# A constant table of 97 rows loaded as 96 rows and one, in a stage of its own, and the order of stages planned anew

### What does this kernel compute?

```python
# attention, per batch and head: a pooled softmax attention and a banded one
out_up    = repeat(sm_attn(mean4(q), mean4(k), mean4(v)), 4)      # pooled by 4 along the sequence
out_local = softmax(where(|i - j| < 4, q @ k.T / 8, -1e9)) @ v
x = (out_up + out_local) as (4, 576, 512)
# transform and first feed-forward
u  = x + real(fft(fft(x, axis=1), axis=2))
un = (u - mean(u)) / sqrt(var(u) + 1e-6)
x  = u + relu(un @ w_ch1) @ w_ch2                                 # 512 -> 2048 -> 512
# second feed-forward, gated
h  = relu(x @ w_in)                                               # 512 -> 1024
c  = 3-tap convolution of h along the sequence, one filter for each feature
out = (h * sigmoid(c)) @ w_out
```

### What does the change do?

The load of trigs is cut into rows 0 to 95 and row 96, the semaphore count that its reader waits for is raised to match, and the load of both transform tables is taken out of the stage load_c.1 (which now loads the convolution's weights alone) and becomes load_c.2. PLAN is another order of the same stages; the counts of the warm stages differ too (68 products before, 81 after).

```diff
-                else:
-                    sp.dma_start(cwr[:], cw_v).then_inc(cw_in, 16)
+                elif i == 1:
+                    sp.dma_start(cwr[:], cw_v).then_inc(cw_in, 16)
+                else:
                     sp.dma_start(trigd[:], trigd_d).then_inc(trig_in, 16)
-                    sp.dma_start(trigs[:], trigs_d).then_inc(trig_in, 16)
+                    sp.dma_start(trigs[0:96], trigs_d[0:96]).then_inc(trig_in, 16)
+                    sp.dma_start(trigs[96:97], trigs_d[96:97]).then_inc(trig_in, 16)
...
                 if r == 0 and kind == 0:
-                    pe.wait_ge(trig_in, 32)
+                    pe.wait_ge(trig_in, 48)
```

The beginning of PLAN, before and after:

```diff
-    load_q.0 load_k.0 load_c.0 load_c.1 warm.15.0 flip_q.0.0 flip_q.0.1 keep_q.0.0 keep_q.0.1 load_q.1 warm.1.0
-    flip_k.0.0 pool_q.0 flip_k.0.1 keep_k.0.0 keep_k.0.1 load_k.1 pool_k.0 warm.4.0 score.0.0 load_vw.0 score.0.1
-    mask.0.0 top_l.0.0 mask.0.1 exp_l.0.0.0 top_l.0.1 exp_l.0.0.1 load_vw.1 top_d.0.0 top_d.0.1 exp_d.0.0.0
-    exp_d.0.0.1 exp_d.0.1.0 warm.15.0 flip_q.1.0 invert.0.0 exp_d.0.1.1 flip_q.1.1 norm_l.0.0 keep_q.1.0 keep_q.1.1
-    flip_k.1.0 exp_l.0.1.0 pool_q.1 flip_k.1.1 keep_k.1.0 load_q.2 keep_k.1.1 exp_l.0.1.1 pool_k.1 warm.1.0 flip_p.0.0
-    load_k.2 score.1.0 keep_p0.0.0 keep_p1.0.0 invert.0.1 score.1.1 load_vg.0 norm_d.0 mask.1.0 load_w2.0.0 mask.1.1
-    norm_l.0.1 load_w2.0.1 top_l.1.0 load_w2.0.2 warm.5.0 flip_p.0.1 top_l.1.1 exp_l.1.0.0 load_w2.0.3 keep_p0.0.1
-    load_w1.0.0 top_d.1.0 keep_p1.0.1 load_w1.0.1 warm.3.0 flip_pd.0 top_d.1.1 exp_d.1.0.0 load_w1.0.2 pool_v.0
-    keep_pd.0 load_w1.0.3 exp_d.1.0.1 warm.2.0 flip_q.2.0 flip_q.2.1 keep_q.2.0 keep_q.2.1 load_q.3 flip_k.2.0
+    load_q.0 load_c.0 load_k.0 load_vg.0 load_vw.0 warm.15.0 flip_q.0.0 flip_q.0.1 keep_q.0.0 keep_q.0.1 pool_q.0
+    warm.5.0 flip_k.0.0 flip_k.0.1 keep_k.0.0 load_q.1 keep_k.0.1 pool_v.0 pool_k.0 load_k.1 warm.4.0 score.0.0
+    score.0.1 load_vw.1 top_d.0.0 mask.0.0 top_l.0.0 exp_d.0.0.0 exp_d.0.0.1 top_d.0.1 exp_l.0.0.0 mask.0.1
+    exp_l.0.0.1 top_l.0.1 load_vg.1 warm.12.0 flip_q.1.0 load_c.1 exp_l.0.1.0 invert.0.0 flip_q.1.1 norm_l.0.0
+    load_q.2 keep_q.1.0 keep_q.1.1 warm.3.0 flip_k.1.0 exp_d.0.1.0 pool_q.1 load_c.2 flip_k.1.1 keep_k.1.0 exp_d.0.1.1
+    keep_k.1.1 exp_l.0.1.1 pool_k.1 warm.1.0 flip_p.0.0 invert.0.1 load_k.2 score.1.0 keep_p1.0.0 keep_p0.0.0 norm_d.0
+    score.1.1 top_d.1.0 load_w2.0.0 norm_l.0.1 mask.1.0 load_w2.0.1 top_d.1.1 exp_d.1.0.0 load_w1.0.0 warm.3.0
+    flip_p.0.1 exp_d.1.0.1 top_l.1.0 load_w1.0.1 keep_p1.0.1 keep_p0.0.1 pool_v.1 load_w1.0.2 exp_l.1.0.0 mask.1.1
+    warm.2.0 flip_pd.0 load_w1.0.3 top_l.1.1 exp_d.1.1.0 load_w2.0.2 exp_d.1.1.1 load_w2.0.3 keep_pd.0 load_vg.2
...
```

More of the change, by code:

```diff
@@ L89 @@
[L89 to L138, removed]
@@ L139 @@
-    seq.1.3.1 expand.1.5 keep_qs.1.3 mix.1.3 mix_p.1.3 score.8.0 relu.1.5 split.1.5 contract.1.4 mask.8.0 top_l.8.0
-    expand.1.6 top_d.8.0 exp_l.8.0.0 contract.1.5 exp_d.8.0.0 exp_d.8.0.1 relu.1.6 exp_l.8.0.1 score.8.1 split.1.6
-    expand.1.7 top_d.8.1 round_u.2.0 round_u.2.1 low_u.2.0 round_u.2.2 low_u.2.1 contract.1.6 round_u.2.3 low_u.2.2
-    keep_q.9.0 low_u.2.3 keep_q.9.1 invert.8.0 relu.1.7 flip_k.9.0 norm_l.8.0 split.1.7 flip_k.9.1 mask.8.1 expand.2.0
-    load_k.10 pool_q.9 top_l.8.1 exp_d.8.1.0 exp_d.8.1.1 keep_k.9.0 contract.1.7 relu.2.0 keep_k.9.1 exp_l.8.1.0
@@ L144 @@
-    split.2.0 pool_k.9 flip_p.8.0 exp_l.8.1.1 keep_acc.1 score.9.0 keep_p1.8.0 invert.8.1 expand.2.1 store_acc.1
-    keep_p0.8.0 norm_d.8 mask.9.0 norm_l.8.1 top_l.9.0 contract.2.0 relu.2.1 split.2.1 exp_l.9.0.0 top_d.9.0
-    expand.2.2 exp_l.9.0.1 flip_p.8.1 relu.2.2 exp_d.9.0.0 split.2.2 contract.2.1 exp_d.9.0.1 keep_p0.8.1 keep_p1.8.1
-    invert.9.0 norm_l.9.0 expand.2.3 score.9.1 relu.2.3 split.2.3 flip_pd.8 mask.9.1 contract.2.2 keep_pd.8 top_l.9.1
-    top_d.9.1 exp_l.9.1.0 flip_q.10.0 flip_q.10.1 keep_q.10.0 pooled.8 load_q.11 keep_q.10.1 flip_k.10.0 keep_up.8
@@ L149 @@
-    pool_v.10 exp_l.9.1.1 flip_k.10.1 keep_k.10.0 weigh.8.0 keep_k.10.1 load_k.11 exp_d.9.1.0 flip_p.9.0 join.8.0
-    exp_d.9.1.1 pool_k.10 pool_q.10 weigh.8.1 load_vg.11 keep_p1.9.0 expand.2.4 join.8.1 load_vw.10 invert.9.1
-    keep_p0.9.0 norm_l.9.1 score.10.0 relu.2.4 split.2.4 norm_d.9 flip_p.9.1 mask.10.0 contract.2.3 fold.8 keep_p1.9.1
-    top_d.10.0 top_l.10.0 exp_d.10.0.0 keep_p0.9.1 expand.2.5 exp_l.10.0.0 contract.2.4 relu.2.5 exp_d.10.0.1
-    split.2.5 exp_l.10.0.1 score.10.1 expand.2.6 mask.10.1 top_l.10.1 flip_pd.9 relu.2.6 exp_l.10.1.0 split.2.6
@@ L159 @@
-    keep_p1.10.1 load_vw.11 keep_p0.10.1 exp_l.11.0.0 join.9.1 top_d.11.0 fold.9 contract.2.7 exp_d.11.0.0
-    exp_l.11.0.1 flip_pd.10 keep_acc.2 exp_d.11.0.1 keep_pd.10 score.11.1 invert.11.0 store_acc.2 relu.3.0 norm_l.11.0
-    flip_q.12.0 top_d.11.1 flip_q.12.1 keep_q.12.0 mask.11.1 pooled.10 keep_q.12.1 load_q.13 flip_k.12.0 top_l.11.1
-    pool_q.12 exp_d.11.1.0 flip_k.12.1 keep_up.10 split.3.0 exp_d.11.1.1 weigh.10.0 load_k.13 pool_v.12 keep_k.12.0
-    exp_l.11.1.0 expand.3.1 join.10.0 keep_k.12.1 exp_l.11.1.1 pool_k.12 flip_p.11.0 load_vg.13 relu.3.1 weigh.10.1
@@ L169 @@
-    keep_sin.2.1 feat.2.2.1 keep_cos.2.2 seq.2.0.0 keep_sin.2.2 turn.2.0 turn.2.1 seq.2.0.1 seq.2.1.0 keep_qs.2.0
-    mix.2.0 expand.3.5 seq.2.1.1 relu.3.5 split.3.5 seq.2.2.0 keep_qs.2.1 mix.2.1 contract.3.4 seq.2.2.1 seq.2.3.0
-    keep_qs.2.2 mix.2.2 expand.3.6 mix_p.2.2 seq.2.3.1 relu.3.6 split.3.6 contract.3.5 keep_qs.2.3 mix.2.3 mix_p.2.3
-    score.12.0 expand.3.7 top_d.12.0 round_u.4.0 mask.12.0 round_u.4.1 round_u.4.2 contract.3.6 top_l.12.0 round_u.4.3
-    relu.3.7 low_u.4.0 exp_d.12.0.0 low_u.4.1 exp_d.12.0.1 low_u.4.2 exp_l.12.0.0 score.12.1 low_u.4.3 split.3.7
@@ L174 @@
-    exp_l.12.0.1 expand.4.0 mask.12.1 top_l.12.1 keep_q.13.0 keep_q.13.1 flip_k.13.0 invert.12.0 relu.4.0 norm_l.12.0
-    flip_k.13.1 exp_l.12.1.0 keep_k.13.0 contract.3.7 keep_k.13.1 load_k.14 pool_k.13 pool_q.13 exp_l.12.1.1
-    top_d.12.1 flip_p.12.0 split.4.0 exp_d.12.1.0 expand.4.1 keep_p0.12.0 keep_p1.12.0 exp_d.12.1.1 keep_acc.3
-    score.13.0 relu.4.1 invert.12.1 store_acc.3 split.4.1 norm_d.12 contract.4.0 top_d.13.0 mask.13.0 norm_l.12.1
-    expand.4.2 top_l.13.0 exp_d.13.0.0 exp_d.13.0.1 exp_l.13.0.0 flip_p.12.1 score.13.1 keep_p0.12.1 keep_p1.12.1
@@ L184 @@
-    keep_p0.13.1 keep_p1.13.1 mask.14.0 top_l.14.0 exp_d.14.0.0 flip_pd.13 exp_d.14.0.1 keep_pd.13 score.14.1
-    exp_l.14.0.0 flip_q.15.0 mask.14.1 pooled.13 top_d.14.1 flip_q.15.1 keep_up.13 pool_v.15 keep_q.15.0 top_l.14.1
-    weigh.13.0 keep_q.15.1 flip_k.15.0 exp_d.14.1.0 join.13.0 flip_k.15.1 exp_d.14.1.1 keep_k.15.0 weigh.13.1
-    exp_l.14.0.1 keep_k.15.1 pool_q.15 expand.4.4 join.13.1 load_vw.15 exp_l.14.1.0 invert.14.0 fold.13 pool_k.15
-    contract.4.3 relu.4.4 exp_l.14.1.1 split.4.4 score.15.0 invert.14.1 expand.4.5 norm_l.14.0 mask.15.0 top_d.15.0
@@ L189 @@
-    norm_l.14.1 flip_p.14.0 top_l.15.0 exp_d.15.0.0 relu.4.5 contract.4.4 norm_d.14 exp_d.15.0.1 keep_p0.14.0
-    split.4.5 keep_p1.14.0 exp_l.15.0.0 score.15.1 exp_l.15.0.1 flip_p.14.1 mask.15.1 expand.4.6 keep_p1.14.1
-    invert.15.0 keep_p0.14.1 norm_l.15.0 top_d.15.1 flip_pd.14 top_l.15.1 relu.4.6 exp_d.15.1.0 contract.4.5 split.4.6
-    exp_l.15.1.0 keep_pd.14 expand.4.7 round_u.5.0 round_u.5.1 low_u.5.0 round_u.5.2 low_u.5.1 flip_p.15.0 round_u.5.3
-    low_u.5.2 relu.4.7 low_u.5.3 pooled.14 exp_d.15.1.1 split.4.7 exp_l.15.1.1 contract.4.6 keep_up.14 invert.15.1
@@ new lines @@
+    pool_k.2 flip_p.1.0 invert.1.1 score.2.0 keep_p1.1.0 keep_p0.1.0 norm_l.1.1 join.0.0 score.2.1 mask.2.0 norm_d.1
+    flip_p.1.1 top_l.2.0 weigh.0.1 mask.2.1 exp_l.2.0.0 pool_v.2 load_vw.2 keep_p0.1.1 join.0.1 keep_p1.1.1 top_l.2.1
+    exp_l.2.0.1 warm.3.0 flip_pd.1 top_d.2.0 fold.0 keep_pd.1 top_d.2.1 warm.2.0 flip_cw exp_l.2.1.0 flip_q.3.0
+    keep_cw flip_q.3.1 pooled.1 keep_q.3.0 load_q.4 keep_q.3.1 flip_k.3.0 exp_l.2.1.1 pool_q.3 flip_k.3.1 keep_k.3.0
+    load_vg.3 wmeans.0.0 keep_k.3.1 exp_d.2.0.0 pool_k.3 load_k.4 exp_d.2.0.1 exp_d.2.1.0 invert.2.0 exp_d.2.1.1
@@ new lines @@
+    norm_l.2.0 keep_up.1 invert.2.1 norm_d.2 weigh.1.0 centre_w1.0.0 flip_p.2.0 norm_l.2.1 join.1.0 score.3.0
+    keep_p1.2.0 keep_p0.2.0 round_w1.0.0 pool_v.3 centre_w1.0.1 score.3.1 weigh.1.1 mask.3.0 round_w1.0.1 flip_p.2.1
+    load_vw.3 low_w1.0.0 top_l.3.0 wmeans.0.1 keep_p1.2.1 join.1.1 exp_l.3.0.0 top_d.3.0 top_d.3.1 exp_d.3.0.0 fold.1
+    keep_p0.2.1 exp_l.3.0.1 mask.3.1 exp_d.3.0.1 top_l.3.1 load_vg.4 flip_pd.2 exp_d.3.1.0 invert.3.0 exp_d.3.1.1
+    centre_w1.0.2 keep_pd.2 norm_l.3.0 exp_l.3.1.0 flip_q.4.0 centre_w1.0.3 flip_q.4.1 low_w1.0.1 pooled.2 keep_q.4.0
@@ new lines @@
+    load_q.5 keep_q.4.1 flip_k.4.0 keep_up.2 exp_l.3.1.1 flip_k.4.1 keep_k.4.0 weigh.2.0 keep_k.4.1 load_k.5 pool_q.4
+    pool_k.4 round_w1.0.2 flip_p.3.0 invert.3.1 keep_p1.3.0 keep_p0.3.0 score.4.0 norm_l.3.1 round_w1.0.3 join.2.0
```

(68 more changed lines are left out.)

99 lines of the change are left out of this document (55 added, 44 removed).

### Where does the old version spend its time?

How to read it: one execution, slowest core, us unless ns; L and a number is a source line. 1 busy time by engine, 2 the same in 40 slices (tenths; PEclk the granted TensorE clock), 3 DMA queues, 4 the chain that set the end, 5 groups by cost and what they waited for, 6 DMA issues and landing times.

```text
span 912.5 us, 17440 instructions
## 1 busy us (share of the span) xinstructions
PE 863.9 (95%) x6858; PEld 798.1 (87%) x6858; DVE 478.7 (52%) x889; ACT 335.5 (37%) x1040; POOL 263.8 (29%) x272
## 2 busy tenths in 40 slices
...
GB/s 93 225 148 75 60 54 54 117 1 66 65 100 32 63 43 85 32 116 24 24 24 215 29 30 29 30 29 31 29 31 1 1 52 1 1 52 0 52 0 52
DMA packets 75476, 49.41 MB, mean 54 GB/s; under 512 B 59185, under 2 KB 64585, under 8 KB 75402
## 3 DMA queue, kind: packets, MB, share of 16 engines
...
## 4 chain that ended last, share of the span: by engine, by line
PE 81%; DVE 7%; SPq 5%; ACT 3%; issue 2%; POOL 1%; DMA 1%; ACTq 0%; DVEq 0%; POOLq 0%
PE banks L741 21%; PE banks L758 20%; PE banks L857 12%; PE banks L842 10%; PE banks L699 3%; PE banks L672 3%; PE banks L648 2%; PE banks L589 2%; SPq L466 2%; PE banks L611 1%; PE banks L570 1%; PE banks L714 1%; SPq L471 1%; PE banks L728 1%; SPq L480 1%
## 5 line engine op out<-in xcount | busy, mean ns | idle before, releaser
L1196 DVE SCALAR_TENSOR_TENSOR hL<-banks,hH 128x256 fp32r<-128x256 f32 x144 | 60.8, 422 | 197.8 <-ACT hH L956 197.3
L956 ACT ACTIVATE hH<-banks 128x256 fp32r<-128x256 f32 x144 | 55.1, 383 | 253.8 <-PE banks L741 253.5
L741 PE MATMUL banks<-unH,w1aH 128*128 128x256 f32 x288 | 86.0, 299 | 3.6 <-DVE hL L1196 3.5
L1483 POOL TENSOR_TENSOR astage<-astage,rstd_bc 128x1024 f32<-128x1024 f32 x9 | 21.5, 2392 | 228.2 <-DVE astage L1326 228.2
L758 PE MATMUL banks<-hH,w2aH 128*128 128x256 f32 x288 | 84.8, 294 | 0.0
L741 PE MATMUL banks<-unH,w1bH 128*128 128x256 f32 x288 | 82.3, 286 | 0.0
L758 PE MATMUL banks<-hH,w2bH 128*128 128x256 f32 x288 | 82.1, 285 | 0.0
L741 PE MATMUL banks<-unL,w1bH 128*128 128x256 f32 x288 | 82.1, 285 | 0.0
L741 PE MATMUL banks<-unH,w1bL 128*128 128x256 f32 x288 | 82.1, 285 | 0.0
L758 PE MATMUL banks<-hL,w2bH 128*128 128x256 f32 x288 | 82.1, 285 | 0.0
L758 PE MATMUL banks<-hH,w2bL 128*128 128x256 f32 x288 | 82.0, 285 | 0.0
...
## 6 DMA issues: line engine op xcount, KB each, us to landing
...
```

The lines of the kernel that those rows point to most:

```text
L741: last = nc.tensor.matmul(bank[0][:, 0:CT], w[wp][:, t, P * m:P * m + P], (unH, unL)[xp][:, t, :], start=(t == 0 and i == 0), stop=(t == P ...
L956: nc.scalar.activation(hH[:, m % 2, :], bank[0][:, 0:CT], ACT.Relu).then_inc(hH_ok, 1)
L1196: nc.vector.scalar_tensor_tensor(hL[:, m % 2, :], bank[0][:, 0:CT], 0.0, hH[:, m % 2, :].bitcast(F32), ALU.max, ALU.subtract).then_inc(hL_ ...
L1483: nc.gpsimd.tensor_tensor(astage[:], astage[:], rstd_bc[:].unsqueeze(1).to_broadcast([P, PB, CT]), ALU.mult).then_inc(scaled, 1)
```

### What were the times without the change?

| | before |
|---|---|
| median of 3 runs (lowest to highest) | 915.1 us (914.88 to 916.21) |
| the profiled execution | 914.35 us, its span 912.5 us |
| PE busy in the span | 863.9 us (95%) |
| DVE, ACT, POOL busy | 478.7, 335.5, 263.8 us |
| mean granted TensorE clock | 0.966 of full speed |
| 0 to 100 us: PE busy, granted clock in steps of 20 us | 75.5 us; 0.94, 0.63, 0.88, 0.67, 0.77 |
| granted clock, 16 to 20, 20 to 32, 32 to 36 us | 0.70, 0.50, 0.67 |
| 100 to 450 us: PE idle | 12.2 us of 350 |
| 475 to 485 us: PE idle | 5.4 us of 10 |

### What did the forecast say?

The prediction took TensorE as busy nearly always from about 100 us, and the head before it as bound by loads. Its terms, 11 + 2 + 2 - 1 - 1, were given as 13 to 14 us: 915.1 - 13.6 = 901.5 us, between 894 and 908.

### Faster or slower?

The edit saved 2.7% of the run time.

The kernel after took 890.6 us (median of 4 runs, 888.97 to 893.16), the kernel before 915.1 us on the same chips: a ratio of 0.9732, with a 95% interval of 0.9704 to 0.976. The profiled execution took 889.25 us, its span is 887.4 us, 25.1 us shorter than before.

A forecast was written before the change was run, and what follows sets the result against it.

The forecast's parts named there:

- the first cause: In the head, the 438.0 KB trigs load of 97 rows seems to pass one DMA engine, taking some 17 us.
- 11 + 2 + 2 - 1 - 1: Whole kernel: stillness 11, half-speed work 2, earlier v 2, less later k 1 and new waits 1; given as 13 to 14 us.
- 174 to 315 GB/s: In the head, the DMA rate claimed before and between the slow slices, which move 23 to 29 GB/s.
- 11.1 us of stillness: In the head, TensorE's 11.12 us wait, with the second pair's q and k slow to issue, goes nearly whole.
- about 2 us of work at half clock: In the head, clock at 0.50 until about 33 us; the work done at half speed gives back 1 to 3 us.
- so little changes: In the middle, TensorE is idle only 12.2 us in 350, so little was expected to change there.
- The wait of 5.4 us: Around 480 us, this wait stays, since the end of the order is the same there.
- the earlier loads of v: In the head, first pair's v loads at the start, taking 1 to 3 us from TensorE's 4.9 us wait for probabilities.
- k behind the mask: In the head, the first pair's k, now loaded behind the mask, costs about 1 us.
- new waits: New waits from the new order, costing 0 to 3 us, entered in the sum as 1.
- The rival: 4 MB weights queue before later q and v; two half-clock TensorE waits, other middle waits: 918 us; slower by over 0.2%: 0.05.

### Why was the prediction wrong?

The direction and the first cause were right, the size was not: 13.6 us forecast, 24.6 measured. (The terms of the forecast's sum as written, 11 + 2 + 2 - 1 - 1, give 13; the 0.6 us change nothing below. Its 174 to 315 GB/s before and between the slow slices leave out one of 143 and one of 106.)

**The table of 97 rows went through one engine, and splitting it gave back what was forecast.** The forecast took 11.1 us of stillness and about 2 us of work at half clock from it. With the split alone, in the old order, the kernel took 900.5 us, 14.1 less than before. Up to the first product of the transform it had 11.1 us less idle time and 2.9 us less busy time, and the stretch from there to the transpose of rstd, which ends the ordered part, took 387.2 us, as before (386.9). This is the larger part of the result. The Trainium skill, DMA: Bandwidth & Descriptors, section "Why a DMA increments its semaphore by 16 and not by 1", states the rule: a transfer issued by SP uses the largest number of engines, at most 16, that divides its slowest dimension. By that rule 97 rows, a prime number, use 1 engine and 96 rows use 16. The traces agree: before, the 16 engines together moved 23 to 29 GB/s and were busy for 0.06 of their time in such a slice (19.2 to 21.6 us), which is one of 16, and no such stretch is left after.

**The new order was priced at next to nothing, and it gave 9 to 10 us. This is the step that failed.** The forecast said that in the middle TensorE is idle for only 12.2 of 350 us, "so little changes". That left the middle out of the sum. Two things are wrong with it. It judged what an order can give by the busy share, which counts products at half clock as busy; and it took a small idle share for a fixed one. (The wait of 5.4 us near the end of the ordered part, which the forecast said would stay, did stay.) From the first transform product to the transpose of rstd the old order took 386.9 us and the new one 378.6, with 3,300 and 3,301 TensorE instructions: 4.8 us less idle, and 3.5 us less busy for the same work, about 2 us of it by the clock (an estimate from windows of 1 us). The old order up to the first transform product with the new one behind it, and the table split, took 891.4 us, within 0.8 us of the whole change, where the split alone took 900.5; the other way round, new up to that product and old behind it, it took 901.5. In the three kernels with the new order behind that product (one of them with the table unsplit) the middle is 378.6 or 378.7 us with 13.0 to 13.9 us idle; with the old order unedited, in three as well, it is 386.9 to 387.2 us with 17.5 to 17.8 us idle.

**Main causes, with their numbers.** 14.1 of the 24.6 us: the sequence table (trigs) no longer passes through one DMA engine. 9.1 us on top: the new order of the stages behind the first transform product. What is left, about 1 us, is the new order ahead of that product (the head), and within the spread of the runs.

**The head's new order was priced at zero in sum, and that was about right.** The forecast set 2 us for the earlier loads of v against 1 us for k behind the mask and 1 us for new waits. In the profiled executions the first transform product comes 3.0 us earlier than with the split alone (79.6 and 82.6 us), and TensorE's wait for GpSimd's probabilities in the head, 3.1 us with the split alone, did go away, but VectorE's sums, for which TensorE waited 2.9 us at that product, now cost 4.7 us. By the medians about 1 us is left of it; with the new head before the old rest, the kernel took 901.5 us, no less than with the old head. In its traced execution a VectorE instruction beside GpSimd took 3.62 us, where the same one took 0.50 us in the kernel after, TensorE waited 3.26 us behind it and then went at a clock of 0.53 for 8 us; so what the head's order is worth depends on such delays, and 1 us is no firm number.

**Reordering alone moved the stillness and did not remove it.** The new order places the table later, in front of the third pair's k and the weights, and unsplit it makes TensorE wait 11.6 us for that k. With the new order and the unsplit table the kernel took 908.05 us in the median, so the split is worth 14.1 us in the old order and about 17.5 us in the new one (by runs on different chips). In the profiled executions it is worth 13.9 and 14.6 us. So whether the two parts simply add up is not shown.

**The rival did not come.** It had the weights, queued ahead of q and v of later pairs, stop TensorE twice: only one wait of 2.0 us for a q is left in the trace after.

**What stays open: which stages of the new order make the middle shorter.** With the two longest waits that only the old middle has (2.62 and 1.49 us) repaired by moving a few stages on VectorE, the kernel took 898.5 us and not the 891 to 894 that this would give if they were the cause. The waits were gone, but one of 1.44 us came up 4 us later, and the clock fell in the same two places. One kind of delay is seen in the traces: the longer of these two waits, 2.62 us, follows a VectorE instruction on 72 x 2 values that took 1.90 us beside GpSimd, where its median is 0.21 us. No run takes this delay away by itself, so what it costs is not known. So the cause is shown down to "the order behind the first transform product" and to its two kinds of loss, idle time and (in part of the 3.5 us) products at a low clock, but not to single stages.
